# Second product of a two-layer feed-forward turned round: g as the weight, w_out moving

## The edit

The second product takes 64 x 128 blocks of g_hi or g_lo as the weight and moves 192 columns of w_out. Its sums have tokens on partitions: four blocks of 192 columns in two banks. A pair has 24 such matmuls in each half, for 10 of 512 columns before; the first product keeps its 9 of 512 columns in each half. The new order puts the 9 first-product matmuls of the lower half among the 24 second-product ones of the upper half, then the 9 of the upper half among the 24 of the lower half. The sums of layer two are now stored as they are copied. Those of layer one are copied, transposed on TensorE and cut as x is, so z's transposes go and y's come. The last pairs run by halves too, not as 128-partition matmuls.

```diff
-        out_hi = sb("out_hi", [P, 2, steps, P], F32R)
-        out_lo = sb("out_lo", [P, 2, steps, P], F32R)
-        out_tail = sb("out_tail", [P, 2, steps, P], F32R)
+        out_hi = sb("out_hi", [P, 2, steps, d_model], F32R)
+        out_lo = sb("out_lo", [P, 2, steps, d_model], F32R)
...
+        sums = [a.rearrange("p (b x) -> p b x", b=2)[:, :, 0:2 * d_model] for a in acc]
+        sum_block = [[v[:, j // 2, j % 2 * d_model:(j % 2 + 1) * d_model] for j in range(tile_rows)] for v in sums]
...
+            def second(half, f, layer, side, i):
+                bank, step, part, block = i // 12, i // 6 % 2, i % 6 // 2, i // 12 * 2 + i % 2
+                g = f + step
+                tokens = slice(block * P, (block + 1) * P)
+                return nc.tensor.matmul(sum_block[side][block], (g_hi, g_hi, g_lo)[part][half, g % RING, tokens],
+                                        (out_lo, out_hi, out_hi)[part][half, layer, g, :],
+                                        start=half is lower and g == 0 and i % 12 == 0,
+                                        stop=half is upper and g == steps - 1 and i % 12 == 11)
+
+            def second_lower(s, f, layer, side, i):
+                if i % 12 == 0 and not (isinstance(s, int) and s == 0):
+                    pe.wait_ge(up_bank[i // 12], s)
+                if i in (0, 6):
+                    pe.wait_ge(hi_ready, 2 * s + i // 6 + 1)
...
+                elif i in (4, 10):
+                    pe.wait_ge(lo_ready, 2 * s + i // 6 + 1)
+                mm = second(lower, f, layer, side, i)
+                if i % 12 == 11:
+                    mm.then_inc(low_bank[i // 12], 1)
+
+            def second_upper(s, f, layer, side, i):
+                if i % 12 == 0:
+                    pe.wait_ge(low_bank[i // 12], s + 1)
+                mm = second(upper, f, layer, side, i)
+                if i % 12 == 11:
+                    mm.then_inc(up_bank[i // 12], 1)
+                elif i == 17:
+                    mm.then_inc(up_even, 1)
...
-            def two_steps(first, second, last_first, last_second, turns):
+            def two_steps(first, lower_pair, upper_pair, turns):
...
+                slots = 2 * 9 // 2
+                begins = [-(-8 * k // 3) for k in range(slots + 1)]
+                for k in range(slots):
+                    first_lower(c, f + k // 4 if k < 8 else f + 1, layer, feed, t, k if k < 4 else k - 4)
+                    for i in range(begins[k], begins[k + 1]):
...
+                        if upper_pair is not None:
+                            second_upper(*upper_pair, i)
...
+                for k in range(slots):
+                    first_upper(c, f + k // 5, layer, feed, t, k % 5)
+                    for i in range(begins[k], begins[k + 1]):
...
+                        if lower_pair is not None:
+                            second_lower(*lower_pair, i)
...
-            def z_turns(t, n):
+            def y_turns(t, n, side, z_before):
...
-                return {8: (lambda: z_ready_to_turn(t), lambda: turn_begin(z_block, 1),
-                            lambda: turn_half_done(n), lambda: turn_end(z_block, 1, z_turned))}.get
+                return {8: (None, None, lambda: y_ready_to_turn(t, z_before), lambda: turn_begin(y_block, side)),
+                        10: (lambda: turn_half_done(n), lambda: turn_end(y_block, side, y_turned), None, None)}.get
...
-            for f in range(steps - LAG, steps):
-                second_product(last_q + steps + f, f, 1, 0)
-            z_ready_to_turn(tiles - 1)
-            turn_whole(z_block, 0, z_turned)
...
+            sums_of_bank(pairs[2], 1, pairs[2], 0)
+            sums_of_bank(None, 1, pairs[2], 1)
...
+            def copy_z(phase_no, t, side):
+
+                act.wait_ge(up_bank[1], steps // 2 * phase_no)
...
+                nc.scalar.activation(o_tile[:, :, :].rearrange("p (b j) d -> p b (j d)", b=2), sums[side], ACT.Copy
+                                     ).then_inc(z_copied, 1)
```

More of the change, by code:

```diff
@@ L180, in build_program @@
         low_odd = sem("low_odd")
[L181 to L185, removed]
+        low_bank = [sem(f"low_bank{i}") for i in range(2)]
+        up_bank = [sem(f"up_bank{i}") for i in range(2)]
+        up_even = sem("up_even")
         y_copied = sem("y_copied")
-        y_summed = sem("y_summed")
+        y_turned = sem("y_turned")
         y_hi_ready = sem("y_hi_ready")
@@ L208, in weight_part @@
             hid = slice(chunk * chunk_cols, (chunk + 1) * chunk_cols)
-            fs = slice(chunk * chunk_steps, (chunk + 1) * chunk_steps)
+            half = chunk_steps // 2
+            ks = slice(half * (part % 2), half * (part % 2 + 1))
+            fs = slice(chunk * chunk_steps + ks.start, chunk * chunk_steps + ks.stop)
+            if part >= 2:
+                return stage_out[:, slot, ks, :], out_hi[:, layer, fs, :], out_lo[:, layer, fs, :]
             return [(stage_in[:, slot, :], in_hi[:, layer, hid], in_lo[:, layer, hid]),
[L211 to L214, removed]
+                    (stage_tail[:, slot, :], in_tail_hi[:, layer, hid], None)][part]
         def low_part(n):
@@ L315, in _ @@
                              x_rows[:, bass.ds((t + 3) * tile_rows - halo, halo + tile_rows), :]).then_inc(x_loaded, 16)
-                sp.wait_ge(o_ready, 2 * (t + 1))
+                sp.wait_ge(z_copied, t + 1)
                 sp.dma_start(out_rows[:, bass.ds(t * tile_rows, tile_rows), :], o_tile[:, :, :]).then_inc(o_stored, 16)
-            for t in range(tiles - 3, tiles):
-                sp.wait_ge(o_ready, 2 * (t + 1) + (1 if t == tiles - 1 else 0))
+            for t in range(tiles - 3, tiles - 1):
+                sp.wait_ge(z_copied, t + 1)
                 sp.dma_start(out_rows[:, t * tile_rows:(t + 1) * tile_rows, :], o_tile[:, :, :]).then_inc(o_stored, 16)
-            sp.wait_ge(o_stored, 16 * tiles)
+            half = tile_rows // 2
+            sp.wait_ge(z_copied, tiles)
+            sp.dma_start(out_rows[:, rows - tile_rows:rows - half, :], o_tile[:, 0:half, :]).then_inc(o_stored, 16)
+            sp.wait_ge(z_last, 1)
+            sp.dma_start(out_rows[:, rows - half:, :], o_tile[:, half:, :]).then_inc(o_stored, 16)
+            sp.wait_ge(o_stored, 16 * (tiles + 1))
         @block.tensor
@@ L366, in first_upper @@
                     mm.then_inc(h_ready, 1)
[L368 to L409, removed]
@@ new lines, in second_lower @@
+            def second_lower(s, f, layer, side, i):
[3 more added lines that the diff above has]
+                    pe.wait_ge(hi_ready, 2 * s + i // 6 + 1)
+                if i == 10 and isinstance(s, int) and s == tiles * steps - 1:
+                    pe.wait_ge(last_lo, 1)
+                elif i in (4, 10):
[3 more added lines that the diff above has]
+                    mm.then_inc(low_bank[i // 12], 1)
@@ L468, in turn_end @@
                 up.then_inc(done, 1)
[L470 to L480, removed]
-                        first_upper(before, f1 + 1, layer, feed, t, part + 1)
-                    if part == 3 and last_second is not None:
-                        main_upper(*last_second, 0)
-                for part in range(5):
-                    if first is not None:
-                        first_lower(c, f + 1, *first[2:], part)
-                    if last_second is not None:
-                        s, g, layer, acc = last_second
-                        if part < 2:
-                            main_upper(s, g, layer, acc, part + 1)
-                        else:
-                            if part == 4 and gate is not None:
-                                gate()
-                            main_upper(s, g + 1, layer, acc, part - 2)
@@ L496, in two_steps @@
-            def two_steps(first, second, last_first, last_second, turns):
-                gate_mid, turn_mid, gate_end, turn_last = turns if turns is not None else (None,) * 4
-                finish_pair(last_first, last_second, first, gate_mid)
+            def two_steps(first, lower_pair, upper_pair, turns):
+                gate_mid, turn_mid, gate_end, turn_last = turns if turns is not None else (None,) * 4
+                c, f, layer, feed, t = first
+                slots = 2 * 9 // 2
[3 more added lines that the diff above has]
+                    for i in range(begins[k], begins[k + 1]):
+                        if i == 23 and gate_mid is not None:
+                            gate_mid()
+                        if upper_pair is not None:
+                            second_upper(*upper_pair, i)
@@ L500, in two_steps @@
                 if turn_mid is not None:
                     turn_mid()
-                c, f, layer, feed, t = first
-                for part in range(4):
-                    if second is not None:
-                        s, g, layer_g, acc = second
-                        tail_lower(s, g + part // 2, layer_g, acc, part % 2)
-                    first_upper(c, f, layer, feed, t, part)
```

(169 more changed lines are left out.)

124 lines of the change are left out of this document (32 added, 92 removed).

## What the kernel has to compute

```python
x = attn_ref(x, weight_gen).reshape(8192, 192)   # 7 taps, softmax weights, 8 heads of 24

def moe(x, w_in, w_out):                         # w_in 192x2048, w_out 2048x192
    h = x @ w_in
    g = np.where(h > 0.0, h, np.exp(np.minimum(h, 0.0)) - 1.0)
    return g @ w_out

def moe2(x, w_in, w_out):
    h = x @ w_in
    g = h * np.clip(h + 3.0, 0.0, 6.0) / 6.0
    return g @ w_out

result = moe2(moe(x, ...), ...)
```

## Baseline

| what | value |
|---|---|
| median of 3 runs | 1190.62 us (1188.9 to 1190.83) |
| profiled execution: its time, its span | 1189.7 us, 1187.9 us |
| PE matmuls: busy, share of the span, count | 1158.9 us, 98%, 10080 |
| PEld weight loads | 1098.2 us, 92%, 10080 |
| DVE, ACT, POOL busy | 855.2 us (72%), 751.4 us (63%), 728.4 us (61%) |
| chain that ended last, by engine | PE 92%, DVE 4%, POOL 2%, ACT 1%, DMA 1% |
| granted TensorE clock, mean share | 0.999 |
| mean of one 64x512 matmul, of one 64x128 weight load | 391 to 399 ns, 184 to 186 ns |

### One profiled run, no edit

One profiled execution on the slowest core, in us unless ns is written; L12 is line 12 of the kernel. 1 busy time (PEld: TensorE's weight loads), 2 busy tenths in 40 slices (PEclk: granted clock), 3 DMA queues, 4 the chain that ended last, 5 costly groups with the idle time before them and its releaser, 6 DMA issues.

```text
span 1187.9 us, 27423 instructions
## 1 busy us (share of the span) xinstructions
PE 1158.9 (98%) x10080; PEld 1098.2 (92%) x10080; DVE 855.2 (72%) x1200; ACT 751.4 (63%) x1298; POOL 728.4 (61%) x554
## 2 busy tenths in 40 slices
PE   3999999999999999999999999999999999999998
PEld 2776888899988999999999999999999999999997
DVE  4779587795868868587795868868687695876443
ACT  3876666656666575665656666575665756666564
POOL 5879656565565656556565665656556565565563
PEclk9999999999999999999999999999999999999999
DMA  7311001010000000000010000000000010000000
GB/s 196 101 45 56 2 18 34 14 37 0 17 33 17 33 0 17 33 17 33 0 50 0 17 33 17 33 0 17 33 17 33 0 50 1 13 0 14 2 1 28
DMA packets 15550, 31.60 MB, mean 27 GB/s; under 512 B 1444, under 2 KB 9762, under 8 KB 15520
## 3 DMA queue, kind: packets, MB, share of 16 engines
q1 hardware_dynamic: 15520, 31.19, 8.1%
HBM read 24.89 MB, written 6.29 MB: 26 GB/s over the span
## 4 chain that ended last, share of the span: by engine, by line
PE 92%; DVE 4%; POOL 2%; ACT 1%; DMA 1%; issue 0%; SPq 0%; DVEq 0%; ACTq 0%
PE h L363 22%; PE h L346 21%; PE acc L405 14%; PE acc L395 14%; PE acc L385 10%; PE acc L376 9%; POOL g_lo L1051 1%; DVE tap L878 1%; DVE g_full L894 1%; PE acc L443 1%; DMA x_tile<-in_x 1%; PE acc L447 0%; ACT g_hi L637 0%; DVE pre L885 0%; DVE h L856 0%
## 5 line engine op out<-in xcount | busy, mean ns | idle before, releaser
L1051 POOL TENSOR_TENSOR g_lo<-g_full,g_hi 128x512 fp32r<-128x512 f32 x511 | 685.6, 1342 | 445.1 <-ACT g_hi L637 444.4
L637 ACT ACTIVATE g_hi<-g_full 128x512 fp32r<-128x512 f32 x512 | 322.6, 630 | 108.8 <-PE acc L405 99.6
L898 DVE SCALAR_TENSOR_TENSOR g_full<-pre,h 128x512 f32<-128x512 f32 x256 | 174.1, 680 | 138.5 <-ACT pre L624 138.4
L885 DVE TENSOR_SCALAR pre<-h 128x512 f32<-128x512 f32 x240 | 165.8, 691 | 141.8 <-PE h L363 140.8
L621 ACT ACTIVATE pre<-pre 128x512 f32<-128x512 f32 x240 | 151.9, 633 | 168.6 <-DVE pre L885 166.9
L624 ACT ACTIVATE pre<-h 128x512 f32<-128x512 f32 x256 | 153.4, 599 | 128.6 <-PE h L363 125.0
L346 PE MATMUL h<-feed_hi,in_lo 64*128 64x512 f32 x512 | 204.5, 399 | 2.0 <-DVE g_full L894 1.2
L363 PE MATMUL h<-feed_hi,in_lo 64*128 64x512 f32 x512 | 203.8, 398 | 0.0
L376 PE MATMUL acc<-g_lo,out_tail 64*128 64x512 f32 x508 | 199.7, 393 | 2.5 <-POOL g_lo L1051 2.4
L363 PE MATMUL h<-feed_tail,in_tail_hi 64*128 64x512 f32 x512 | 202.1, 395 | 0.0
L346 PE MATMUL h<-feed_lo,in_hi 64*128 64x512 f32 x512 | 201.3, 393 | 0.1
(11 more groups left out here) (123 smaller groups left out, 3274.0 us busy)
## 6 DMA issues: line engine op xcount, KB each, us to landing
x_tile<-in_x SPq DMA_DIRECT2D x14, 960.0 KB
result<-o_tile SPq DMA_DIRECT2D x16, 384.0 KB, 2.3
stage_out<-in_moe_w_out SPq DMA_DIRECT2D x8, 384.0 KB, 3.8
stage_in<-in_moe_w_in SPq DMA_DIRECT2D x8, 256.0 KB, 2.9
gen<-in_weight_gen SPq DMA_DIRECT2D x16, 112.0 KB, 2.2
stage_tail<-in_moe_w_in SPq DMA_DIRECT2D x16, 64.0 KB, 2.9
stage_tail<-in_moe_w_in SPq DMA_DIRECT2D x8, 128.0 KB, 3.2
x_tile<-in_x SPq DMA_DIRECT2D x1, 768.0 KB
```

The costliest lines, as they stand in the source:

```text
L637: nc.scalar.activation(g_hi[:, f % RING, :], g_full[:, f % RING, :], ACT.Copy).then_inc(hi_ready, 1)
L885: nc.vector.tensor_scalar(pre[:, f % RING, :], h_bank[f % RING][:, :], 0.0, None, ALU.min).then_inc(min_ready, 1)
L898: nc.vector.scalar_tensor_tensor(out=g_full[:, slot, :], in0=pre[:, slot, :], scalar=1.0, in1=h_bank[slot][:, :], op0=ALU.min, op1=ALU.mul ...
L1051: nc.gpsimd.tensor_tensor(g_lo[:, slot, :], g_full[:, slot, :], g_hi[:, slot, :].bitcast(F32), ALU.subtract).then_inc(lo_ready, 1)
```

## On the chip

| | before | after |
|---|---|---|
| median of the runs | 1190.39 us (4 runs, 1188.9 to 1190.83) | 1359.7 us (4 runs, 1344.35 to 1365.7) |
| profiled execution: its time, its span | 1189.7 us, 1187.9 us | 1354.72 us, 1352.9 us |
| granted TensorE clock, mean share | 0.999 | 0.986 |
| usual pair of hidden steps (median distance of one pair's first matmul to the next pair's) | 4.43 us | 4.87 us |

The account below looks back on a forecast made before the run. TensorE was taken to bound the kernel, its matmuls covering 98% of the span. A pair would take 5.5 us for 4.4; 256 pairs add 280 us at 0.115 us a short matmul, 230 at 0.11: 1450 us, range 1340 to 1570.

Parts of the forecast that it names:

- the weight load paces the short matmuls: Second product: 192 columns take 0.087 us, less than the next 128-column weight load, so short matmuls go at 0.11 to 0.12 us.
- the two halves load side by side: TensorE's weight loads: those of the two halves overlap and do not queue; loads of one half begin 0.12 us apart.
- 0.115 us for a short matmul: Second product: the load's pace for each 192-column matmul, 0.11 to 0.12 us; 24 of them take 2.76 us.
- the slower stream sets both stretches: Each pair: 9 long matmuls (2.1 us) run against 24 short (2.76 us), then halves swap; 5.5 us a pair for 4.4.

## Review

### Why the prediction was right, and which of its steps failed

The kernel became slower, 1359.7 us for 1190.39, where 1450 us were forecast with a range of 1340 to 1570. The direction and the main cause were right; the point was 90 us too high. One step failed, one term was a little off, and one cost was not foreseen. That the time lies in the range is in part luck: without the unforeseen cost the kernel takes 1305.31 us, below the range. In what follows a pair is a pair of hidden steps, of which the kernel runs 256, and a half is one of the two halves of 64 partitions in which TensorE works.

**Right: the weight load paces the short matmuls.** This is the main cause of the outcome. Turning the product round makes the moving operand 192 columns, which last 0.087 us at the rate of the 512-column matmuls (0.232 us each), while every matmul still needs a new weight of 128 columns, and its load takes 0.112 us. So the 24 short matmuls of a half and pair need 24 x 0.112 = 2.69 us for the 10 x 0.232 = 2.32 us of the ten long ones they replace, although they move 10% fewer columns (4608 for 5120). That is 0.37 us a pair and 94 us of the 165 us by which the span grew. Moving 64 columns in place of 192 left the distance at 0.11 us as long as the granted clock was 1.00. Loading 96 weight columns in place of 128 took it to 0.09 us, the usual pair from 4.87 to 4.27 us, and the time (with TensorE's loop written out in both) from 1305.31 to 1158.56 us. (A narrower weight also fills fewer output rows, which no run parts from its load; but in the kernel before two loads of one half already began 0.12 us apart where no long matmul ran ahead of them.) Splitting the old second-product matmuls, each in two of 256 columns, which just cover a load, cost only 1.1%.

The Trainium skill's page "TensorE: Matmul & The Clock Gate" (LDWEIGHTS (loading the stationary operand)) has a load take, in ns, its number of columns divided by 1.2; the estimate for 128 columns by this rule is 107 ns. These runs nearly agree, with 0.112 us, as long as the granted clock is 1.00; at 0.50 they do not, for the distance was 0.213 us there, and the rule names no clock.

**Right: the two halves load side by side.** The forecast took the loads of the two halves not to queue for each other, from loads that overlapped behind transposes. After the change both halves start a load every 0.11 us, 0.02 us apart.

**Mis-sized a little: 0.115 us for a short matmul.** Measured were 0.112 us. Over 48 matmuls a pair and 256 pairs this is 37 us less.

**Failed: "the slower stream sets both stretches".** The forecast let 9 long matmuls of one half wait for 24 short ones of the other, twice a pair, 2 x 2.69 = 5.38 us at the measured 0.112 us. The usual pair takes 4.87 us. The half that has done its long matmuls begins with the short ones of the next stretch while the other half still does its own, so both halves are nearly always busy: 9 x 0.232 + 24 x 0.112 = 4.78 us of 4.87. The sum that holds is that of one half's own work, not that of the longer stretch; with 64 moving columns, at the same distances, the pair took just this sum, 4.77 us. The difference, 0.5 us in 256 pairs, is about 128 us that the forecast had too much. By the same sum, another order of the same matmuls could give back at most 0.1 us a pair, an estimated 25 us.

**Not foreseen: the jump back of TensorE's loop, about 50 us.** The loop body grew with the number of matmuls, from about 630 to 1080 with as many weight loads. At each of 12 jumps TensorE stood still for 2.0 to 2.3 us, and the granted clock fell to 0.50 behind nine of them. The profile's waits name VectorE's g, but the branch that closes the loop took 3.4 us (median) where the same branch took 0.21 us before; and with the loop written out, and VectorE's work unchanged, the idle time was gone, the clock stayed at 1.00, and the time fell to 1305.31 us. In the kernel before there is no such wait at the jump. Its instruction queue moved 0.33 MB for 2.72 MB after: in its trace no block of instructions is fetched between 239.9 and 1114.0 us, while the changed kernel fetches about 11 blocks of 16384 bytes in every round of the loop, one of them from 259.7 to 260.9 us, during the first jump.

The Trainium skill's page "Runtime: NRT & Kernel Launch" (Instruction fetch mechanics) says that TensorE's instruction memory holds 2048 instructions, and that a taken branch whose target is not in the "current 2-page window" stalls the engine until that page is fetched. The runs agree with a stall that depends on the 2048: a body of about 1264 matmuls and loads jumped back without a wait, one of about 2160 waited 2.0 to 2.3 us. They do not agree with a window of two of the page's blocks of 256 instructions, for the body of 1264 would not fit there either. No run tries bodies between the two, so where the stall sets in is open.

The terms together: the forecast's sum was 280 us at 0.115 us a short matmul (its point, 1450 us, lay between this and its 230 us at 0.11). Less 37, less 128, and 50 more, it gives 165 us, as much as the spans differ; the forecast's sums are rounded, so part of this agreement is chance.

### What to carry to other kernels

Count a stream of matmuls by the longer of the moving columns and the next weight load, not by columns alone: in this number format 128 weight columns took 0.112 us, as long as about 250 moving columns, so a product turned round keeps the pace of its columns only where its new moving side is at least that long. Where two halves of the array run different streams, add up each half's own work over the whole period, and do not take the slower of each stretch at once. And when a change multiplies the instructions of a loop, look at the first instruction behind the jump back: an idle time there that comes in every round, with a long branch just before it, is a reason to try the loop written out, whatever engine the waits name.

### What the runs showed of the hardware

- A weight load follows TensorE's clock: in the run with 64 moving columns the short matmuls' distance went from 0.11 us at a granted clock of 1.00 to 0.213 us where it was 0.50 (18 distances from 1000.85 to 1004.69 us).
- With the moving columns cut to 64 the granted clock fell to 0.50 after about 120 us and stayed there to the end of a run of 2327.64 us, although the profile has TensorE busy for 98% of it. The same order of matmuls with 192 columns and the loop written out kept 1.00.
- The same branch back to the loop's start took 0.21 us (median) with a body of about 1264 matmuls and loads, and 3.4 us with one of about 2160.
- Matmuls of the two halves did not start in the program's order: at 703.47 us the upper half began short matmuls that stand behind the lower half's long one of 703.80.
- Behind an idle time of 2 us at the loop's jump the granted clock was 0.54 in the stretch from 264 to 267 us; the second pair behind a jump took up to 8.45 us in place of 4.87. With no jump, runs agreed within 0.6 us; with it they spread over 21 us.
